# A new timetable for the first 18 attention steps, the mean of V in the eviction's bias, and a re-timed entry of the dense layers

**Trace summary.** How to read it: one execution, slowest core, us unless ns; L and a number is a source line. 1 busy time by engine, 2 the same in 40 slices (tenths; PEclk the granted TensorE clock), 3 DMA queues, 4 the chain that set the end, 5 groups by cost and what they waited for, 6 DMA issues and landing times.

```text
span 998.8 us, 12866 instructions
## 1 busy us (share of the span) xinstructions
PE 909.4 (91%) x4136; PEld 711.4 (71%) x4137; DVE 372.6 (37%) x618; ACT 333.9 (33%) x495; POOL 451.1 (45%) x310
## 2 busy tenths in 40 slices
PE   4889999999997879999999986799999999999970
PEld 2566767666765668887888765688888888888860
DVE  4476666686702423313322325122222222222234
ACT  2345555565432224433443331122222222222220
POOL 2016575654555652222622255740160557665645
PEclk8699999999998889999999997899999999999995
DMA  3324544421217999990200059751471969896648
GB/s 80 77 69 110 138 120 128 116 70 45 49 30 226 328 290 291 290 284 1 85 1 1 11 170 325 256 165 42 170 250 42 320 237 324 294 334 235 230 143 277
DMA packets 161711, 166.18 MB, mean 166 GB/s; under 512 B 47908, under 2 KB 117124, under 8 KB 161672
## 3 DMA queue, kind: packets, MB, share of 16 engines
q1 hardware_dynamic: 132856, 96.27, 32.2%
q0 software_dynamic: 19968, 54.53, 17.2%
q10 hardware_dynamic: 8848, 14.88, 4.3%
HBM read 110.45 MB, written 51.95 MB: 163 GB/s over the span
## 4 chain that ended last, share of the span: by engine, by line
PE 54%; POOL 4%; issue 3%; DMA 2%; DVE 1%; ACT 1%; POOLq 0%; ACTq 0%; DVEq 0%
PE ps_scores L1376 14%; PE ps_po L1400 14%; PE ps_scores L1269 4%; PE ps_scores L1271 3%; PE ps_scores L1270 3%; PE ps_ab L1254 3%; PE ps_ab L1256 3%; PE ps_ab L1255 3%; PE ps_scores L1385 3%; PE ps_po L1363 1%; POOL y_low L716 1%; POOL y_high L726 1%; POOL rows_dram L638 1%; PE ps_po L1300 1%; DMA y_high<-done_dram,pos_done 1%
## 5 line engine op out<-in xcount | busy, mean ns | idle before, releaser
L571 POOL TENSOR_TENSOR w_lo<-w_raw,w_hi 128x2048 fp32r<-128x2048 f32 (+1 forms) x47 | 180.3, 3838 | 155.0 <-DMA w_hi<-in_moe_w_dram 48.2
L1226 PE MATMUL ps_po<-probs,v_sums 128*128 128x258 f32 (+1 forms) x384 | 142.1, 493 | 0.8 <-ACT o_sums L772 0.4
L630 POOL TENSOR_TENSOR h_gate<-h_quad,h_over 128x512 f32<-128x512 f32 x48 | 61.7, 1286 | 177.2 <-ACT h_quad L801 176.9
L934 DVE TENSOR_REDUCE row_max<-ps_scores 128x1 f32<-128x768 f32 x96 | 91.7, 957 | 77.6 <-PE ps_scores L1198 77.2
L1135 DVE TENSOR_SCALAR h_relu<-ps_scores 128x512 f32<-128x512 f32 x27 | 18.7, 691 | 243.4 <-PE ps_scores L1376 243.4
L764 ACT ACTIVATE probs<-ps_scores 128x768 f32<-128x768 f32 x96 | 77.7, 810 | 94.2 <-PE ps_scores L1214 94.2
L1226 PEld LDWEIGHTS ps_po<-probs,v_sums 128*128 128x128 f32 x384 | 66.3, 191 | 55.7 <-issue 51.9
L1269 PE MATMUL ps_scores<-w_hi,gT_hi 128*128 128x512 f32 x192 | 79.4, 413 | 19.1 <-DVE gT_lo L982 19.1
L982 DVE TENSOR_TENSOR gT_lo<-h_gate,gT_hi 128x512 fp32r<-128x512 f32 x48 | 42.3, 881 | 142.5 <-ACT gT_hi L804 142.5
L1400 PE MATMUL ps_po<-w_hi,h_T_hi 128*128 x216 | 87.2, 404 | 0.0
L1376 PE MATMUL ps_scores<-w_hi,x_T_hi 128*128 x216 | 85.0, 393 | 1.6 <-DVE x_T_lo L1130 1.6
(11 more groups left out here) (167 smaller groups left out, 1579.0 us busy)
## 6 DMA issues: line engine op xcount, KB each, us to landing
w_raw<-in_moe_w_dram SPq DMA_DIRECT2D x32, 1024.0 KB, 7.2
w_hi<-in_moe_w_dram POOLq DMA_DIRECT2D x32, 1024.0 KB, 7.5
rows_dram<-zero_row SPq DMA_DIRECT2D x1, 26624.0 KB, 100.9
done_dram<-zero_row SPq DMA_DIRECT2D x1, 7936.0 KB, 128.6
x_rows<-rows_dram ACTq DMA_DIRECT2D x29, 256.0 KB, 4.5
done_dram<-y_rows ACTq DMA_DIRECT2D x27, 256.0 KB, 3.0
w_hi<-in_moe_w_in_dram POOLq DMA_DIRECT2D x8, 512.0 KB, 5.1
w_raw<-in_moe_w_in_dram SPq DMA_DIRECT2D x8, 512.0 KB, 4.1
```

Of the source, the lines that this page charges most:

```text
L571: return pool.tensor_tensor(w_lo[:, slot, bass.ds(at, n)], w_raw[:, slot, bass.ds(at, n)], w_hi[:, slot, bass.ds(at, n)].bitcast(F32), ALU ...
L934: dve.reduce_max(mx[:, h % 2, t:t + 1], s_bank(s), AX_X).then_inc(s_max_made, 1)
L1226: ins = pe.matmul(ps_po[:, at:end], VS[:, n % 2, c, :], Pf[:, g % 3, at:end], start=(c == 0), stop=(c == QT - 1))
```

**Old kernel.**

| What | Before |
|---|---|
| Time, median of 3 runs | 1004.06 us (1000.5 to 1007.16) |
| The profiled execution: time, span | 1000.5 us, 998.8 us |
| TensorE busy | 909.4 us (91%) |
| VectorE, ScalarE, GpSimd busy | 372.6, 333.9, 451.1 us |
| First matmul of attention step 0 (`scores_T`) | starts at 32.51 us |
| Step 12's `scores_T` | starts at 72.26 us |
| First matmul of the dense layers | starts at 295.13 us |
| First matmul of the second dense layer | starts at 307.66 us |

**Reference program.**

```python
q_bits, k_bits = (q @ proj > 0), (k @ proj > 0)          # 6 bits, a bucket each
mask = q_bucket[:, None] == k_bucket[None, :]
scores = np.where(mask, q @ k.T / sqrt(D), -1e9)
scores = scores - scores.max(-1)
attn = exp(scores); attn /= attn.sum(-1) + 1e-9          # no match at all: all equal, so the mean of V
x = attn @ v                                             # heads side by side: 1536 x 512
h = x @ w_in                                             # 512 -> 2048
g = h where h >= 1, 0 where h <= -1, else (h + 1)**2 / 4
y = g @ w_out                                            # 2048 -> 512, input of the experts
...
```

**Patch.** The score rows of heads 1 and 2 (rows 6 to 17) are no longer computed one per step from step -4 on, but two at a time in steps 0, 1, 2, 5, 6 and 7; the preparation of heads 1 to 5 moves to later steps. TensorE runs extra transposes (`warm`) in three places at the start. The eviction now takes two ScalarE instructions: one on a single column makes the mean of V times the guard 1e-9, and the main one adds it to the sums as a bias, so `normalize` is a single multiplication. On entry to the dense layers GpSimd issues two weight fetches instead of seven, the others one by one after the gates; the fill of two DRAM buffers with zeros waits for the last of the weights.

```diff
+        def score_rows(g):
+
+            if QT <= g + LEAD < 3 * QT:
+                first = {0: 6, 1: 8, 2: 10, 5: 12, 6: 14, 7: 16}.get(g)
+                return () if first is None else (first, first + 1)
+            return (g + LEAD,) if 0 <= g + LEAD < STEPS else ()
...
# SyncE
-                if (h := due(g, 24)) is not None and h >= 2:
+                if (h := due(g, 24, 24, 20, 16, 18, 20)) is not None and h >= 2:
                     load_raw(h)
...
-                if (h := due(g, 4)) is not None:
+                if (h := due(g, 4, 3)) is not None:
                     load_shift(h)
...
             for i in range(LATE + 1, HALF0):
                 load_out_weights(i)
-
+            sp.wait_ge(late_raw[HALF0 - 1], 16)
+            sp.wait_ge(late_hi[HALF0 - 1], 16)
             sp.dma_start(rows_dram...
...
# GpSimd, normalize(n)
                 pool.wait_ge(s_of_made, n + 1)
                 wait(pool, s_xt_made, n)
-                pool.tensor_scalar(meanv[rows], Of[rows, S:S + 1], 1.0 / (S + GUARD), None, ALU.mult).then_inc(s_mean_made, 1)
                 pool.wait_ge(s_rr_in, 16 * (n + 1))
-                pool.wait_ge(s_mean_made, n + 1)
-                pool.tensor_tensor(x0[rows, :], Of[rows, 0:S], Rr[rows, :], ALU.mult).then_inc(s_x0_made, 1)
-                pool.tensor_scalar(Rr[rows, :], Rr[rows, :], NO_SUM, meanv[rows, 0:1], ALU.is_gt, ALU.mult).then_inc(s_um_made, 1)
-                pool.wait_ge(s_x0_made, n + 1)
-                pool.wait_ge(s_um_made, n + 1)
...
-                    last = pool.tensor_tensor(XT[rows, ch, kc, to:to + w], x0[rows, low:low + w], Rr[rows, low:low + w], ALU.add)
+                    last = pool.tensor_tensor(XT[rows, ch, kc, to:to + w], Of[rows, low:low + w], Rr[rows, low:low + w], ALU.mult)
...
# GpSimd, entry of the dense layers
             pool.wait_ge(s_xt_made, HEADS - 1)
-            pool.wait_ge(s_pv_done, STEPS)
-            for i in range(LATE, HALF0):
-                out_weights_hi(i)
+            pool.wait_ge(s_st_done, STEPS)
+            out_weights_hi(LATE)
+            out_weights_hi(LATE + 1)
...
             for m in range(HALF0):
                 glue(m)
-                if 1 <= m <= HALF0 - LATE:
-                    out_weights_lo(m + LATE - 1)
+                if LATE + 2 + m < HALF0:
+                    out_weights_hi(LATE + 2 + m)
+                if LATE <= m < HALF0:
+                    pool.wait_ge(s_gt_lo, m + 1)
+                    out_weights_lo(m)
...
# ScalarE, evict(n)
                 if n > 0:
-                    act.wait_ge(s_x0_made, n)
-                    act.wait_ge(s_mean_made, n)
+                    act.wait_ge(s_of_made, n)
+                act.activation(guard[:, 0:1], ps_po[:, S:S + 1], ACT.Identity, bias=obias[:, n % 2:n % 2 + 1],
+                               scale=mscale[:, n % 2:n % 2 + 1]).then_inc(s_guard_made, 1)
+                act.wait_ge(s_guard_made, n + 1)
+                if n > 0:
+                    act.wait_ge(s_xt_made, n)
                     act.wait_ge(s_rs_in, 16 * n)
-                act.activation(Of[:, :], ps_po[:, 0:S + 2], ACT.Identity, bias=obias[:, n % 2:n % 2 + 1]).then_inc(s_of_made, 1)
+                act.activation(Of[:, :], ps_po[:, 0:S], ACT.Identity, bias=guard[:, 0:1]).then_inc(s_of_made, 1)
...
-                if (h := due(g, 19, 19, 16)) is not None:
+                if (h := due(g, 19, 15, 11, 13, 15, 18)) is not None:
                     raw_copy(h)
-                if (h := due(g, 17, 17, 15)) is not None:
+                if (h := due(g, 17, 14, 10, 12, 14)) is not None:
                     hi_copy(h, 0)
-                if (h := due(g, 16, 16, 14)) is not None:
+                if (h := due(g, 16, 13, 9, 11, 13)) is not None:
                     hi_copy(h, 1)
...
# VectorE, step g: row_max(rows[0]); row_shift(0), then q_lo(0), k_lo(0); q_lo, k_lo of the others;
#   row_max(rows[1]); row_shift of heads 1 and 2; masks, now due(g, 15, 7, 9, 11, 13) and due(g, 14, 7, 8, 11, 13)
...
# TensorE
+            def warm(n):
+
+                for x in range(n):
+                    pe.transpose(ps_po[:, 0:P], ident[:], ident[:])
+
             pe.wait_ge(s_projz_made, 3)
+            warm(14)
             for g in range(FIRST_STEP, STEPS + 1):
                 if 0 <= g + 1 < STEPS:
                     scores_T(g + 1)
-                if 0 <= g + LEAD < STEPS:
-                    scores(g + LEAD)
+                rows = score_rows(g)
+                if rows:
+                    scores(rows[0])
                 if 0 <= g - 1 < STEPS:
                     values(g - 1)
-                if (h := due(g, 19, 19, 16)) is not None:
+                if len(rows) > 1:
+                    scores(rows[1])
+                if (h := due(g, 19, 15, 11, 13, 15, 18)) is not None:
                     raw_T(h)
-                if (h := due(g, 17, 12, 15)) is not None:
+                    if h == 0:
+                        warm(8)
+                if (h := due(g, 17, 12, 10, 12, 14)) is not None:
                     bits(h, 0)
-                if (h := due(g, 16, 12, 15)) is not None:
+                if (h := due(g, 16, 12, 10, 12, 14)) is not None:
                     bits(h, 1)
+                    if h == 0:
+                        warm(14)
```

More of the change, by code:

```diff
@@ L46, in build_program @@
     UNMATCHED = -0.5
-    NO_SUM = 5e8
     GUARD = 1e-9
@@ L138, in build_program @@
         mem, _ = region(T_AT + KC * BANK * 4, T_AT + 2 * KC * BANK * 4)
-        Of = mem("o_sums", [P, S + 2], F32)
+        Of = mem("o_sums", [P, S], F32)
         Rr = mem("row_rinv", [P, S], F32)
         mem, _ = region(T_AT + 3 * KC * BANK * 4, T_AT + 4 * KC * BANK * 4)
-        x0 = mem("x_rows_T", [P, S], F32)
         rsum = mem("row_sum", [P, QT], F32)
         rrec = mem("row_rec", [P, QT], F32)
-        meanv = mem("mean_v", [P, 1], F32)
+        guard = mem("o_guard", [P, 1], F32)
         mem, _ = region(T_AT + 4 * KC * BANK * 4, C_AT)
@@ L152, in build_program @@
         obias = mem("o_bias", [P, 2], F32)
+        mscale = mem("mean_scale", [P, 2], F32)
         c_ones = mem("c_ones", [P, 1], F32)
@@ L297, in build_program @@
         s_rr_in = sem("rr_in")
-        s_mean_made = sem("mean_made")
-        s_x0_made = sem("x0_made")
-        s_um_made = sem("um_made")
+        s_guard_made = sem("guard_made")
         s_xt_made = sem("xt_made")
@@ L542, in _ @@
             pool.memset(obias[:], GUARD)
+            pool.memset(mscale[:], GUARD / (S + GUARD))
             pool.memset(ms[:].bitcast(F32), 0.0).then_inc(s_projz_made, 1)
@@ L553, in _ @@
                                pattern=[[0, 1]], channel_multiplier=-1)
+            pool.affine_select(out=mscale[:, 0:1], in_=mscale[:, 0:1], compare_op=ALU.is_ge, fill=0.0, base=D - 1,
+                               pattern=[[0, 1]], channel_multiplier=-1)
+            pool.affine_select(out=mscale[:, 1:2], in_=mscale[:, 1:2], compare_op=ALU.is_ge, fill=0.0, base=-D,
+                               pattern=[[0, 1]], channel_multiplier=1)
             pool.memset(VS[:].rearrange("p s j d -> p (s j d)"), 1.0)
@@ L957, in _ @@
             for g in range(FIRST_STEP, STEPS + 1):
-                if 0 <= g + LEAD < STEPS:
-                    row_max(g + LEAD)
-                if (h := due(g, 5)) is not None:
+                rows = score_rows(g)
+                if rows:
+                    row_max(rows[0])
+                if (h := due(g, 5, 4)) is not None and h != 1 and h != 2:
                     row_shift(h)
-                if (h := due(g, 15, 11, 14)) is not None:
+                    if h == 0:
+                        q_lo(0)
+                        k_lo(0)
+                if (h := due(g, 7, 3)) is not None and h > 0:
+                    q_lo(h)
+                if (h := due(g, 6, 2)) is not None and h > 0:
+                    k_lo(h)
+                if len(rows) > 1:
+                    row_max(rows[1])
+                if (h := due(g, 5, 4)) is not None and 1 <= h <= 2:
+                    row_shift(h)
+                if (h := due(g, 15, 7, 9, 11, 13)) is not None:
                     masks(h, 0)
-                if (h := due(g, 14, 11, 13)) is not None:
+                if (h := due(g, 14, 7, 8, 11, 13)) is not None:
                     masks(h, 1)
[L966 to L969, removed]
                 if (n := due(g, -8)) is not None:
```

**Forecast.** The prediction took TensorE to bound the kernel, with gains only where it stands still or runs at a lower clock. Its terms, 7 + 3 + 5 + 6 = 21 us, gave 983 us, with a range of 974 to 993.

**After the run.** Run time went down by 1.6%.

The changed kernel took 989.18 us (median of 4 runs, 987.01 to 992.36), the kernel before 1002.84 us on the same chip (1000.5 to 1007.16). The ratio on record, by which changes are judged here, is 0.9844, with a 95% interval of 0.9816 to 0.9872: 1.6% faster, forecast 983 us.

What follows compares the result with a forecast made beforehand.

Steps and rivals of the forecast that it cites:

- The sum of 21 us: Whole kernel: gains of 7 at the start, 3 in the next twelve steps, 5 and 6 around the dense entry.
- TensorE bounds the kernel: Steady attention: TensorE busy 222.05 of 222.87 us, so gains only at the start and on entry to the dense layers.
- Step 0 moves from 32.5 to near 25 us: Start: four score rows of head 1 and its masks move behind step 0, a gain of 7 us.
- The twelve steps behind it take about 3 us less: After step 0: 39.76 us against about 32 for steady steps, four packed rows costing about 3 back; gain 3.
- the 10 counted for the start: Start: 7 us from an earlier step 0 plus 3 us from the next twelve steps.
- the way to a slower kernel: Eviction: TensorE waits 1.3 us in each of 16 heads, other gains cancel, about 1025 us; chance of slower 0.04.
- 4 + 1 us at the first stall: Dense entry: two fetches issued earlier instead of seven before the gate remove about 4 us, plus 1 of low clock.
- 6 us behind the last head: Last head's normalization: a 2.88 us fix-up and a pass of about 1.9 us leave GpSimd's list, gaining 6 us.
- The delayed zero fill has slack: Zero fill of DRAM buffers: delayed, it still has slack before its first reader; no gain or loss counted.

**Why the prediction was right in its range and too high in its gain.**

The forecast of 983 us (974 to 993) held the measured 989.2 us, and the direction was right. The sum of 21 us was too large: the profiled span fell by 13.6 us. The main cause of the outcome is GpSimd's shorter `normalize`: **with the mean of V alone put into the kernel before, it took 992.99 us instead of 1002.16, and the stage of the dense layers, from their first matmul to the last wait of the second layer, 287.77 us instead of 299.66** (286.55 with the whole change). That stage was 286.2 to 287.8 us in all four profiles with the short `normalize` and 294.8 to 301.5 in all three with the long one. The other two parts without this one were not run together.

- *TensorE bounds the kernel, and only where it stands still or loses clock can time be won.* This held for the gains in the dense layers and for the eviction. In the steady attention TensorE was busy for 222.05 us before and 222.09 after, so the loss there is waits alone. At the start a third thing came in, the work that the new timetable moves behind step 0.
- *Step 0 moves from 32.5 to near 25 us, a gain of 7.* The mechanism held: four score rows of head 1 and its masks had stood before it. Step 0 came at 20.99 to 24.21 us in four profiles with the new timetable (32.51 to 33.42 with the old one).
- *The twelve steps behind it take about 3 us less.* This term had the wrong sign: they took 45.0 to 46.4 us in four profiles instead of 39.8 to 42.6 in three with the old timetable. The prediction took it that the old steps' waits and low clock would go and that four packed rows would cost about 3 us back. The moved work is near that size: three score rows and one head's turning and hash bits more, about 2.7 us by the distances of such matmuls at full clock (an estimate). What failed is the other half. The waits stayed as long: 5.6 us in the twelve steps before and after, since an old wait of 3.15 us gave place to one of 3.56 us for head 3's masks, which stand behind head 2's row shift in VectorE's list. And the low clock stayed (0.87 on the mean before, 0.84 after): TensorE waits 4.2 us for VectorE before step 0 and runs at a granted clock of 0.50 from 20.9 to 32.5 us. With 32 more transposes in that wait step 0 began at 1.00, but the twelve steps still took 44.96 us. How much of the loss is lower clock than before stays open, as profiles of the old timetable differ by 3 us among themselves. With the timetable alone the kernel took 998.43 us: about 5 us of gain (ratio 0.9951), of the 10 counted for the start; its one profile doesn't show where these 5 us lie.
- *The eviction's extra instruction was left out of the sum* and stood only as the way to a slower kernel, at 1.3 us a head. It costs 0.41 us at most heads. The instruction takes 0.351 us for one column, the eviction had just fitted into TensorE's slack before (one wait of 0.4 us in the whole of attention), and 13 heads now wait, 5.7 us in all. Without that instruction (rows without a match then lose the mean of V) the changed kernel took 982.88 us, at a ratio of 0.979 instead of 0.984, and the waits fell to 0.4 us. By the two profiles this missing term is 5.3 us, and the start gained 5.9 us instead of 10; the dense layers gave 2 us more than forecast, which leaves the 7 us between 21 and 13.6. The range of some 10 us to either side took that up: the time lies in it although one term had the wrong sign and another was missing.
- *The dense entry gains 4 + 1 us at the first stall and 6 us behind the last head.* 11 us were forecast, 13.1 measured, so the size was nearly right; the credit for the first stall was given wrongly. The first stall was put down to the seven fetches, but it needs both the old `normalize` and the seven fetches before the gate: with either part alone it falls from 6.69 us to 2.94 (shorter `normalize`) or 3.09 (two fetches). The stall behind the last head belongs to `normalize` alone: with the re-timed fetches alone it grew from 4.50 to 7.11 us, as TensorE came to it sooner, with the mean of V alone it was gone, and with it the low clock that followed it (twelve matmuls took 5.3 us there, from 366.55 to 371.81 us, where twelve at the higher clock start within 2.7).
- *The delayed zero fill has slack.* This held: it was issued at 330.9 us instead of 321.7, the first of the two buffers was filled 96.3 us later, by about 427 us, and the first instruction that writes into it came at 464.1 us. The time from the last wait of the second layer to the end was 404.2 us against 404.0.

The three parts taken singly gain 4.9, 10.8 and 6.3 us by their ratios, 22 in all; together they gain 15.6. Two of them shorten the same first stall, which is a reason but was not separated from the rest.

**What to carry to other kernels.**

Where an engine in the middle of a chain has other work in its in-order list (here GpSimd: gates, weights, the last head), shortening that work pays exactly where a gate stands behind it, and two cures for one stall are not to be added up. Before moving work to an engine that seems idle (ScalarE was busy for a third of the span), look at the one instruction whose end releases the bottleneck: an operation on a single column in front of it took 0.35 us and made TensorE wait 0.41 us at most heads, as the slack was already used up. And a head start counts only as far as the work behind it keeps its length: step 0 came 11.5 us earlier, step 12 only 6. Before a longer stretch is put down to a wait that is new in it, add up the waits of both kernels: here they came to 5.6 us in each.

**What the runs showed of the hardware.**

A subtraction on VectorE took three times as long when it began beside a subtraction of GpSimd's. The row of the instruction that makes the gate's low part, min/median/max in ns over 48 of them: the kernel before, and the kernel after, in which GpSimd's 2.4 us subtraction on the weights waits for it:

```profile
L982 DVE TENSOR_TENSOR gT_lo<-h_gate,gT_hi x48: 691/693/2230, 306.8 to 594.0; 128x512 fp32r<-128x512 f32 x48
```

```profile
L1001 DVE TENSOR_TENSOR gT_lo<-h_gate,gT_hi x48: 691/693/694, 301.9 to 580.3; 128x512 fp32r<-128x512 f32 x48
```

One such pair in the kernel before, from the timeline; VectorE's starts 0.7 us after GpSimd's and ends 0.55 us after it:

```profile
310.18 2.41 POOL L571 TENSOR_TENSOR w_lo<-w_raw,w_hi 128x1024 fp32r<-128x1024 f32 x1
310.91 2.23 DVE L982 TENSOR_TENSOR gT_lo<-h_gate,gT_hi 128x512 fp32r<-128x512 f32 x1 [2.79 <-ACT gT_hi L804]
```

In the kernel before, exactly six of the 48 are long (2.17 to 2.23 us): those that began during one of GpSimd's subtractions on the weights. The maximum was 2.2 us in the three profiles where GpSimd did not wait (before, timetable alone, mean of V alone), and 0.69 us in those of the re-timed entry, alone and in the whole change. TensorE's waits of 1.09 and 0.82 us for this instruction are gone in these too. The Trainium skill, GPSIMD Engine Reference, section "Specifications", names contention with VectorE's instructions that have two SBUF inputs; this instruction has two, and the trace agrees.
